# Sending the second expert's first weight matrix ahead of the token gather, in a chained attention and mixture-of-experts kernel

### Which function is being tuned?

```python
def _moe_ref(x, modality_id, w_gate, modality_bias, w1, w2):
    logits = x @ w_gate + modality_bias[modality_id]
    e_idx = np.argmax(logits, axis=1)
    ...
    for e in range(E):
        mask = e_idx == e
        if not mask.any():
            continue
        h = np.maximum(x[mask] @ w1[e], 0.0)
        out[mask] = gate_w[mask, None] * (h @ w2[e])

def reference(**kwargs):
    ...
    x = np.ascontiguousarray(attn_out.transpose(0, 2, 1, 3)).reshape(B * S, H * D)
    x = _moe_ref(x=x, **moe_kwargs)
    return _moe2_ref(x=x, **moe2_kwargs)   # the same with no modality bias, and a capacity for each expert
```

### What was edited?

In the branch for the second expert (`free < 1`: no earlier expert of this layer has to be waited for), the load of w1 is issued before SyncE waits for the first gather. After that wait comes w2, as before. The same branch is run once in each layer.

```diff
                     with sp.If((n & 1) > 0 if place else (n & 1) < 1):
                         with sp.If(free < 1):
+                            expert_w1(place, read_layer, read_e)
                             sp.wait_ge(x_gathered[0][planned], 16)
                             with sp.If(n > 1):
                                 sp.wait_ge(w2_ready, NPC * (n - 1))
                                 expert_w2(place, read_layer, read_e)
                             with sp.If(n < 2):
                                 expert_w2(place, read_layer, read_e)
-                            expert_w1(place, read_layer, read_e)
```

### What did one profiled run look like?

How to read it: one execution, slowest core, us unless ns; L and a number is a source line. 1 busy time by engine, 2 the same in 40 slices (tenths; PEclk the granted TensorE clock), 3 DMA queues, 4 the chain that set the end, 5 groups by cost and what they waited for, 6 DMA issues and landing times.

```text
span 375.4 us, 10323 instructions
## 1 busy us (share of the span) xinstructions
PE 351.7 (94%) x3278; PEld 342.0 (91%) x3279; DVE 206.2 (55%) x537; ACT 136.8 (36%) x285; POOL 165.2 (44%) x294
## 2 busy tenths in 40 slices
PE   6699999898999999999999997999999999999990
PEld 6679888798999999999999996899999999999990
DVE  5977776877895545555555593834115544155110
ACT  4567767124552222122222341024125555155210
POOL 4999972335564333322222262416234444244311
PEclk9999999899999999999999999799999999999997
DMA  7989962689994111011012401197189995691100
GB/s 237 415 333 327 401 255 86 182 280 390 390 396 153 42 42 32 32 42 42 31 32 63 189 26 33 33 331 254 44 286 350 336 338 186 249 323 36 31 23 18
DMA packets 31472, 68.41 MB, mean 182 GB/s; under 512 B 5525, under 2 KB 21188, under 8 KB 31312
## 3 DMA queue, kind: packets, MB, share of 16 engines
q1 hardware_dynamic: 27696, 57.76, 42.9%
q0 software_dynamic: 3744, 10.23, 8.4%
HBM read 59.15 MB, written 10.14 MB: 185 GB/s over the span
## 4 chain that ended last, share of the span: by engine, by line
PE 78%; DMA 9%; POOL 3%; DVE 3%; issue 2%; SPq 1%; ACT 1%; POOLq 0%; ACTq 0%; DVEq 0%
PE p_h L1264 37%; PE p_o L1286 29%; DMA nat<-in_rkv 5%; DMA w_sb<-in_moe_w 3%; PE p_xt L1241 2%; PE p_o L1095 2%; PE p_sc L1175 1%; PE p_x L1134 1%; PE p_y L1160 1%; POOL prod L555 1%; POOL prod L553 1%; DMA xg<-x_rows,src_idx 1%; PE p_sl L1208 1%; PE p_y L1145 1%; POOL sc L562 1%
## 5 line engine op out<-in xcount | busy, mean ns | idle before, releaser
L1264 PE MATMUL p_h<-xT,w_sb 128*128 128x128 f32 x1296 | 149.3, 276 | 2.1 <-DMA w_sb<-in_moe_w 1.2
L1264 PEld LDWEIGHTS p_h<-xT,w_sb 128*128 128x128 f32 x1296 | 148.3, 192 | 2.8 <-DMA w_sb<-in_moe_w 1.5
L1027 DVE SCALAR_TENSOR_TENSOR h_lo<-p_h,h_hi 128x512 fp32r<-128x512 f32 x54 | 37.3, 691 | 80.1 <-ACT h_hi L789 78.9
L1044 DVE CUSTOM_DVE_ANT_0 lg_prod<-y_row,wg_all 128x384 f32<-128x384 f32 x112 | 55.7, 553 | 41.7 <-ACT y_row L799 41.6
L1286 PE MATMUL p_o<-w_hi,h_hi 128*128 x216 | 75.3, 349 | 0.0
L789 ACT ACTIVATE h_hi<-p_h 128x512 fp32r<-128x512 f32 x54 | 32.3, 598 | 112.7 <-PE p_h L1264 112.7
L1286 PE MATMUL p_o<-w_lo,h_hi 128*128 x216 | 73.1, 338 | 0.0
L1286 PE MATMUL p_o<-w_hi,h_lo 128*128 x216 | 73.1, 338 | 0.0
L596 POOL TENSOR_TENSOR dst_mark<-zeros 128x1 f32<-128x1 f32 x54 | 15.0, 278 | 105.9 <-DVE y_row L1044 66.3
L875 DVE TENSOR_TENSOR w_lo<-w_raw,w_hi 128x1024 fp32r<-128x1024 f32 x36 | 41.9, 1220 | 7.5 <-ACT w_hi L686 7.5
L596 POOL TENSOR_TENSOR src_mark<-zeros 128x1 f32<-128x1 f32 x54 | 19.5, 362 | 49.0 <-PE p_xt L1241 33.6
(11 more groups left out here) (183 smaller groups left out, 361.2 us busy)
## 6 DMA issues: line engine op xcount, KB each, us to landing
w_raw<-in_moe_w SPq DMA_DIRECT2D x12, 1536.0 KB, 9.9
w_sb<-in_moe_w SPq DMA_DIRECT2D x12, 1536.0 KB, 9.3
nat<-in_rkv SPq DMA_DIRECT2D x11, 576.0 KB, 9.0
krT<-in_kr_by_dim SPq DMA_DIRECT2D x12, 512.0 KB, 8.3
x_rows<-x_rows SPq DMA_DIRECT2D x12, 192.0 KB, 2.6
out<-zeros SPq DMA_DIRECT2D x1, 2304.0 KB, 15.7
wg_all<-in_moe_w_gate_by_expert SPq DMA_DIRECT2D x1, 1536.0 KB, 7.9
xg<-x_rows,src_now POOLq DMA_INDIRECT x27, 4.0
```

The costliest lines, as they stand in the source:

```text
L1027: stt(h_lo[:, at, :], p_h[n][:, :, :], 0.0, h_hi[:, at, :].bitcast(F32), ALU.max, ALU.subtract).then_inc(h_ready[layer], 1)
L1044: last = nv.tensor_tensor_reduce(out=lg_prod[:, n, :], in0=y_row[par][:, 0:DM], in1=wg2_all[:, e, :], op0=ALU.mult, op1=ALU.add, scale=1.0 ...
L1264: last = mm(p_h[half][:, f, :], w1_sb[place][:, c, col:col + P], xT[:, c, :], start=(c == 0), stop=(c == DC - 1))
```

### How long did it take before?

| What | us |
|---|---|
| median of three runs | 377.14 |
| the profiled execution's own time | 377.30 |
| its span in the trace | 375.4 |
| TensorE busy with matmuls | 351.7 (94%) |
| first layer: first gather issued (L611) | 73.07 |
| first layer: w2 and w1 of the second expert issued | 76.73 and 77.17 |
| first layer: first tile's w1 matmuls start | 77.75 |
| first layer: second tile's w1 matmuls start | 89.55 |
| first layer: spread of the second gate's columns (1.5 MB) issued | 66.24, landing 7.9 later |
| first layer: zeros for x2's logit columns (48 KB) issued | 66.62, landing 8.6 later |
| second layer: first gather issued (L611) | 240.66 |
| second layer: w2 and w1 of the second expert issued | 243.94 and 244.53 |

### What was predicted before the run?

The first layer's path was taken to run through the first gather, then the second expert's w1. First layer 2.2 - 1.2 = +1.0 us, second +0.6, together +1.6: 378.8 us, range 376.6 to 380.9.

### Faster or slower?

Slower: a run takes 0.89% more time than it did.

The changed kernel takes 381.05 us, the median of four runs (379.52 to 382.73), beside 377.22 us for the kernel before: a ratio of 1.0089 with a 95% interval of 1.0050 to 1.0128, slower by 1.9 to 4.8 us. In two later comparisons on one chip each it was 1.0121 (1.0089 to 1.0153) and 1.0126 (1.0100 to 1.0152). The profiled execution took 379.52 us, the quickest of its four, and its span is 377.5 us. So its trace shows about 2 us of a loss that is nearer 4 us in most runs; the experiments come back to this.

A forecast was written before the change was run, and what follows sets the result against it.

The forecast's parts named there:

- the 1.2 us for which TensorE waits: First layer, second tile: sending the second expert's w1 earlier gives back 1.2 us and no more; nothing in the second layer.
- 2.2 us: First layer's first gather: delay from w1 moving beside it, 2.2 us, all on the path of the first tile.
- a full sharing at 3.3: First layer's first gather: fully shared with w1 it would cost about 3.3 us more; w1's head start lowers this.
- a tail upward: Both layers: TensorE sits idle for the gather's delay and its clock, half there, may rise later; no size given.
- the first layer's +1.0 us: First layer's sum: 2.2 us of gather delay less the 1.2 us wait for w1, +1.0 us.
- +0.6 us: Second layer's sum: 1.5 us of gather delay with 0.9 us free, +0.6 us.
- a delay of 1.5 us: Second layer's first gather: delayed 1.5 us, with w1 more than half through when the gather goes out.
- 0.9 us free: Second layer: gather landed at 243.76 and clock-keeping matmuls end at 244.62, so 0.9 us of delay are free.

The follow-up runs named there:

- changed, second trace: The changed kernel run again with nothing changed, for a second trace: 381.18 us (380.71 to 382.85), against 376.88 us for the kernel before.
- changed, third trace: The changed kernel run once more beside the version with w1 early in the first layer only: 381.89 us, ratio 1.0126 to the kernel before.

### Why was the prediction right in direction and short in size?

**The forecast.** 378.8 us, with a range of 376.6 to 380.9, was forecast, slower by 1.6 us. The median came out at 381.05 us, just above the range, slower by 3.8 us, and by 4.3 and 4.75 us in two later comparisons. The direction and the mechanism held. The main cause of the slowdown is that the first gather of a layer, which the first tile waits for, travels beside 1.5 MB of w1 and lands late (5.90 us after its issue instead of 3.38 in the first layer), and that TensorE, idle for that time, then runs the first tile at half its clock (7.10 us instead of 5.62 for 48 matmuls, up to 7.99 in another execution). In the first layer the delay alone cost about what the forecast said; the clock made the loss larger.

**What the change gives.** It was said that the 1.2 us for which TensorE waits for the second expert's w1 is all there is to win. That holds: the wait is gone from the trace, and the next tile starts at once. With one third of w1 sent ahead, in the first layer only, this is won and little lost: in the trace the second tile starts 1.09 us sooner after the gather's issue, and the kernel took 375.60 us against 377.14, a ratio of 0.9963 (0.9941 to 0.9985).

**The delay of the first layer's gather.** 2.2 us was put into the sum, a choice between nothing and a full sharing at 3.3 and not a term worked out. The trace has 2.52, and the other executions with all of w1 ahead 2.4 to 2.5. How much of w1 goes ahead sets it: the gather took 3.38 us with none, 3.59 and 3.69 with 512 KB, 4.69 with 1 MB and 5.78 to 5.90 with 1.5 MB. (It was 5.49 us in the one where the spread of the second gate had been moved away.) With a part of w1 or all of it ahead, the gather landed within 0.9 us of that part. The Trainium skill's page "DMA: Bandwidth & Descriptors", in its section "Queues, rings and completion order", says that a DMA engine takes turns between the rings that have work, and drains a whole packet of one before it goes to the next. By that rule a small transfer can wait for a large piece of a bulk load issued before it; the landings here agree with it (w1 at 78.46 us, the gather, issued 3.0 us behind it, at 78.29), though no run here shows how the packets were cut. (With 512 KB ahead the agreement says nothing, since the gather took hardly longer than by itself.)

**The term that was too small: the clock was a tail and not a part of the sum.** The prediction named it ("a tail upward, since TensorE sits idle for the delay and its clock, half at both places, may rise later") and gave it no number. In the first layer of the quickest of the first four executions it measured 0.36 + 1.48 = 1.8 us (transposes, then w1 matmuls), and in another 0.36 + 2.37 = 2.7 us; in the five traced executions with the changed kernel's first layer and the clock at half it ran from 1.2 to 2.7. That it is a cost of its own was shown from two sides. With 26 more clock-keeping matmuls in the wait, the gather just as late and 1.01 us of idle time, the profiled execution had the matmuls at 5.62 us and lost only 1.15 us to the second tile, which is the delay less the wait for w1. With the gather held back by work on GpSimd and no w1 beside it, the gather itself took 3.31 us, TensorE idled 2.01 us, and the matmuls took 6.75 us. So what was forecast as the first layer's +1.0 us is right for an execution that keeps its clock (+1.15); the five that did not keep it lost 2.3 to 3.9 us.

**The second layer.** +0.6 us was forecast, from a delay of 1.5 us with 0.9 us free. In the first trace the delay was 0.8 us and nothing was lost. In the median it costs 1.7 us: the kernel with w1 early in the first layer only took 380.17 us, and with both 381.89 us on the same chip. The slowest of those executions (384.20 us) shows a gather of 4.85 us, 1.47 us of idle time and then 7.90 us for the first tile's w1 matmuls at half the clock, 3.6 us lost in all. So here too the clock can make the loss larger than the term; but it did so in one of six traced executions, and where the 1.7 us of the median come from is not shown. The slack of 0.9 us was itself not fixed: it is the time for which the clock-keeping matmuls outlast the gather, and in the kernel before they ran largely at half the clock (52 of them in 4.69 us). In the trace of the changed kernel they ran at full speed and were done 3.42 us after the gather's issue, 0.49 us before it landed.

**What stays open.** The traces show how much a late return of the clock costs (half of the time from the start of the tile's w1 matmuls until it is back), but what decides, from one execution to the next, when the clock falls and when it returns was not settled. The kernel before has scatter of its own, 375.7 to 379.7 us in twenty runs on one chip, and its slower runs have no trace. The kernel with the 26 extra matmuls split into runs at 377.6 to 378.8 us and at 381.3 to 383.6 us; the slower cluster has no trace, and that its clock fell is only an argument. The early load in the second layer alone gave 377.42 us against 376.88, ratio 1.0013 (0.9983 to 1.0044), less than the 1.7 us that it adds to the first layer's. The first layer alone gave +1.55 us on one chip (378.43 against 376.88) and +3.0 on another. So the split between the layers is rougher than their sum, and whether they act on each other was not settled.

### What carries over to other kernels?

Before a bulk load is moved ahead of a small transfer that the next engine waits for, ask how much of it will still be moving when the small one starts: 512 KB of 1.5 MB could go ahead at a cost of 0.2 to 0.3 us, and all of it cost 2.5. When a wait on TensorE grows, count the clock as a term of the sum: here it cost 1.2 to 2.7 us beside a delay of 2.5. And when two loads trade places, follow the one that moves back as well: with w2 behind w1 the trace shows 1.2 us won and 2.7 lost to a split that stands in ScalarE's order.

### What did the runs show of the hardware?

- The gather's time, 3.3 to 3.7 us by itself or with 512 KB ahead of it, repeated within 0.12 us (5.78 to 5.90) in six executions with 1.5 MB ahead, in the first layer: the contention there is steady, and the scatter of the totals is not made there. In the second layer it is not: 3.70 to 4.85 us in six executions, against 3.1 before.
- In the first layer TensorE waited 2.0 to 3.4 us for the gather in eight traced executions, and the clock was at half in the first tile of all eight (6.55 to 7.99 us for its 48 w1 matmuls). In the other six it waited 1.0 us or less, and the matmuls took 5.62 us. In the second layer the two longest waits lie close together and differ: 1.47 us and then half the clock, 1.43 us and then the full one.
- The length of the idle time does not order the cost; the moment at which the clock is back at full does. The tile loses half of the time from the start of its w1 matmuls to that moment, within 0.13 us in all eight executions; five of them, in us, with the clock read in stretches of 0.1 us:

| Kernel | idle before the landing | w1 matmuls start | clock back at full | over 5.62 us |
|---|---|---|---|---|
| changed | 3.41 | 79.95 | 83.1 | 1.48 |
| changed, second trace | 2.50 | 80.84 | 85.8 | 2.37 |
| changed, third trace | 2.65 | 80.09 | 84.6 | 2.14 |
| w1 early in the first layer alone | 2.39 | 81.41 | 83.4 | 0.93 |
| gather held, no w1 beside it | 2.01 | 80.39 | 82.8 | 1.13 |

In the first of these the clock had fallen 2.0 us before the gather landed, and in the second only 0.2 us before, so that more of its time at half fell into the tile.

- The clock also falls while TensorE is busy. In the kernel before it was half from 73.0 to 76.4 us, in the midst of small matmuls, 2.4 us behind an idle time of 1.62 us (68.95 to 70.57) in which TensorE waits for the plan; it was back before the first tile, which never felt it. Eleven of the fourteen traces have such an early fall in the first layer. The stretches of the kernel before (busy time of PE, PEld, DVE, ACT and POOL, then the granted clock, the DMA share and GB/s):

```profile
72.00:74.00 2.00, 2.00 (x31) 2.00 (x29) 1.78 (x8) 0.00 (x0) 0.93 (x1) 0.74 0.42 40
74.00:76.00 2.00, 2.00 (x21) 1.89 (x19) 1.76 (x10) 0.00 (x0) 1.06 (x2) 0.50 0.34 97
76.00:78.00 2.00, 1.51 (x14) 1.10 (x13) 1.90 (x5) 0.49 (x1) 0.79 (x3) 0.90 0.49 112
```

- The Trainium skill's page "TensorE: Matmul & The Clock Gate", in its section "Why this matters for your kernels", warns of idle gaps between bursts of matmuls. The traces agree that the clock falls in or behind such a gap (1.00 to 0.50 from 74 to 80 us in the changed kernel), but not behind each one, as the 1.43 us above show.
